# Routing eight tiles early and rearranging the edges of the experts' stage in a fused attention and mixture-of-experts kernel

## The edit

`choose` computes the expert of each token for a range of tiles: tiles 0 to 7 during attention (after the state step of t = 9), tiles 8 to 11 after it. TensorE adds the places of the first batch before the second is known. Tile numbers are multiplied by 128 in `tile_no`, so that one PSUM column sums the whole token number, with two matmuls for each tile in place of one. Inside expert 0 the transposes of `LATER[j]` stand ahead of the first product, and the cast of `win` stands at j = 4 instead of j = 7. In the last expert the first product of unit 7 stands behind the second product of unit 5. The last output leaves PSUM in two halves, and the first products of the dense stage take them half by half.

```diff
@@ constants
+    EARLY = NT - 4
@@
-        psPos = bank[:, 0, 0:NT * E].rearrange("p (t e) -> p t e", e=E)
-        psCnt = bank[:, 1, 0:E]
-        psId = bank[:, 2, 0:2 * NT].rearrange("p (v a) -> p v a", v=2)
+        psPos = bank[:, 1, 0:NT * E].rearrange("p (t e) -> p t e", e=E)
+        psCnt = bank[:, 3, 0:E]
+        psId = bank[:, 2, 0:NT]
@@ GpSimd, constants
-                        pool.iota(tile_no[:].rearrange("p (c b) a -> p b c a", b=B)[:, b], pattern=[[1, CH], [0, NT]],
-                                  base=b * CH, channel_multiplier=0, **f).then_inc(consts, 1)
+                        pool.iota(tile_no[:].rearrange("p (c b) a -> p b c a", b=B)[:, b], pattern=[[P, CH], [0, NT]],
+                                  base=b * CH * P, channel_multiplier=0, **f).then_inc(consts, 1)
@@ ScalarE and VectorE, expert()
-                    if j == (JT - 1 if first else 3):
+                    if j == (4 if first else 3):
@@ ScalarE, after the experts
-            y_out(JT * E, act.value_load(off_i[0:1, E - 1:E], min_val=0, max_val=N), (E - 1) % 2, E - 1)
+            off = act.value_load(off_i[0:1, E - 1:E], min_val=0, max_val=N)
+            ge(act, y_low_ready, E - 1)
+            act.wait_ge(last_half_done, 1)
+            act.copy(x2_h[:, k_halves[0], bass.ds(off, WIN)], psYs[(E - 1) % 2][:, k_halves[0]]).then_inc(last_half_high, 1)
+            act.wait_ge(second_done, JT * E)
+            act.copy(x2_h[:, k_halves[1], bass.ds(off, WIN)], psYs[(E - 1) % 2][:, k_halves[1]]).then_inc(y_high_ready, 1)
@@ VectorE
+            def choose(t0, t1, batch):
+
+                n = t1 - t0
+                ranks = rank_no[:, :].rearrange("p (a e) -> p a e", a=1).to_broadcast([P, n, E])
+                chosen = best[:, t0:t1].rearrange("p (t a) -> p t a", a=1).to_broadcast([P, n, E])
+                dve.wait_ge(logit_ready, t1)
+                dve.wait_ge(consts, 9)
+                dve.scalar_tensor_tensor(tied[:, t0:t1], logit_shift[:, t0:t1], 0.0, ranks, ALU.is_equal,
+                                         ALU.mult).then_inc(choice_step, 1)
+                dve.wait_ge(choice_step, 2 * batch + 1)
+                dve.tensor_reduce(best[:, t0:t1], tied[:, t0:t1], AX.X, ALU.max).then_inc(choice_step, 1)
+                dve.wait_ge(choice_step, 2 * batch + 2)
+                dve.tensor_tensor(one_hot_b[:, t0:t1], tied[:, t0:t1], chosen, ALU.is_equal).then_inc(one_hot_ready, 1)
+                dve.tensor_tensor(above_b[:, t0:t1], ranks, chosen, ALU.is_lt).then_inc(above_ready, 1)
+                dve.tensor_tensor(one_hot[:, t0:t1], tied[:, t0:t1], chosen, ALU.is_equal).then_inc(route_step, 1)
@@
+                if t == EARLY + 1:
+                    choose(0, EARLY, 0)
...
+            choose(EARLY, NT, 1)
@@
-            dve.tensor_copy(tokf[:], psId[:, 1]).then_inc(route_step, 1)
-            dve.wait_ge(route_step, 9)
-            dve.scalar_tensor_tensor(tokf[:], psId[:, 0], float(P), tokf[:], ALU.mult, ALU.add).then_inc(route_step, 1)
-            dve.wait_ge(route_step, 10)
-            dve.tensor_copy(tokid[:], tokf[:]).then_inc(tokid_ready, 1)
+            dve.tensor_copy(tokid[:], psId).then_inc(tokid_ready, 1)
@@ VectorE, after the experts: x2_l in two halves in the same way
...
@@ TensorE
-            keep_awake(pe, 6)
-            pe.wait_ge(one_hot_ready, 1)
...
+            def places(t0, t1, batch):
+
+                n = t1 - t0
+                pe.wait_ge(one_hot_ready, batch + 1)
+                pe.matmul(psPos[:, t0:t1, :], tri[:], one_hot_b[:, t0:t1], start=batch == 0, stop=True, skip_group_check=True)
+                for t in range(t0, min(t1, NT - 1)):
+                    pe.matmul(psPos[:, t + 1:NT, :], ones[:], one_hot_b[:, t:t + 1, :].to_broadcast([P, NT - 1 - t, E]),
                               start=False, stop=True, skip_group_check=True)
+                pe.wait_ge(above_ready, batch + 1)
+                for t in range(t0, t1):
+                    i = pe.matmul(psPos[:, :, :], ones[:], above_b[:, t:t + 1, :].to_broadcast([P, NT, E]),
+                                  start=False, stop=True, skip_group_check=True)
+                return i
+
+            places(0, EARLY, 0)
+            keep_awake(pe, 3)
+            places(EARLY, NT, 1).then_inc(places_done, 1)
@@
-                i = pe.matmul(psId, in_row[:, t], ids[:, t], start=t == 0, stop=t == NT - 1)
+                for v in range(2):
+                    i = pe.matmul(psId, in_row[:, t], ids[:, t, v], start=t == 0 and v == 0, stop=t == NT - 1 and v == 1)
@@ expert()
                 for j in range(JT):
+                    if first:
+                        turn(LATER[j])
                     if j + 2 < JT:
-                        first_product(off, j + 2, JT * e + j + 2)
+                        if not (last and j + 3 == JT):
+                            first_product(off, j + 2, JT * e + j + 2)
...
-                    if first:
-                        turn(LATER[j])
-                    second_product(j, JT * e + j, side)
+                    second_product(j, JT * e + j, side, tell_half=last and j == JT - 1)
+                    if last and j + 3 == JT:
+                        first_product(off, j + 2, JT * e + j + 2)
@@ before the dense stage
-            pe.wait_ge(y_high_ready, E)
...
+                pe.wait_ge(last_half_high, 1)
+                for k in range(KT):
+                    if k == KT // 2:
+                        pe.wait_ge(y_high_ready, E)
+                    for w in (win_h, win_l):
+                        pe.matmul(bank[:, 0, :], w[:, k, 0:P], x2_h[:, k, 0:CHUNK], start=w is win_h and k == 0, stop=False,
+                                  skip_group_check=True)
+                pe.wait_ge(last_half_low, 1)
+                pe.wait_ge(y_low_ready, E)
+                for k in range(KT):
+                    i = pe.matmul(bank[:, 0, :], win_h[:, k, 0:P], x2_l[:, k, 0:CHUNK], start=False, stop=k == KT - 1,
+                                  skip_group_check=True)
                 i.then_inc(hidden_done, 1)
```

More of the change, by code:

```diff
@@ L168, in decay_attention_moe_kernel @@
         ids = sb("ids", [P, NT, 2, NT], BF16, at=small_mem)
-        tokf = sb("tokf", [P, NT], at=small_mem)
         tri = sb("tri", [P, P], BF16, at=small_mem)
@@ L233, in decay_attention_moe_kernel @@
         gated = sem("gated")
+        choice_step = sem("choice_step")
         route_step = sem("route_step")
@@ L271, in decay_attention_moe_kernel @@
         hl_ready = sem("hl_ready")
+        last_half_done = sem("last_half_done")
+        last_half_high = sem("last_half_high")
+        last_half_low = sem("last_half_low")
         y_high_ready = sem("y_high_ready")
@@ L962, in _ @@
                     state_step(t)
+                if t == EARLY + 1:
+                    choose(0, EARLY, 0)
             gates(NT - 2)
             logits(NT - 1)
[L966 to L979, removed]
+            choose(EARLY, NT, 1)
             gates(NT - 1)
             counts, windows, ranks, slots, starts, owners = overflow_tables(dve)
-            dve.wait_ge(route_step, 3)
+            dve.wait_ge(route_step, 2)
             dve.wait_ge(places_done, 1)
             dve.tensor_tensor(place_of[:], psPos, one_hot[:], ALU.mult).then_inc(route_step, 1)
+            dve.wait_ge(route_step, 3)
+            dve.tensor_reduce(place_f[:], place_of[:], AX.X, ALU.add).then_inc(route_step, 1)
             dve.wait_ge(route_step, 4)
-            dve.tensor_reduce(place_f[:], place_of[:], AX.X, ALU.add).then_inc(route_step, 1)
-            dve.wait_ge(route_step, 5)
             dve.tensor_tensor(past_col[:], col0[:, :].rearrange("p (a e) -> p a e", a=1).to_broadcast([P, NT, NT + 1]),
@@ L992, in _ @@
                               ALU.is_le).then_inc(route_step, 1)
+            dve.wait_ge(route_step, 5)
+            dve.tensor_reduce(col[:], past_col[:, :, 1:], AX.X, ALU.add).then_inc(route_step, 1)
             dve.wait_ge(route_step, 6)
-            dve.tensor_reduce(col[:], past_col[:, :, 1:], AX.X, ALU.add).then_inc(route_step, 1)
-            dve.wait_ge(route_step, 7)
             dve.scalar_tensor_tensor(row[:], col[:], -float(P), place_f[:], ALU.mult, ALU.add).then_inc(row_ready, 1)
@@ L1008, in _ @@
             mark_rows(0, 4)
-            dve.wait_ge(route_step, 8)
+            dve.wait_ge(route_step, 7)
             dve.tensor_tensor(ids[:, :, 0], in_col[:], tile_no[:], ALU.mult)
@@ L1074, in _ @@
             n_ov = experts(dve, expert)
-            y_out(E, dve.value_load(off_i[0:1, E - 1:E], min_val=0, max_val=N), (E - 1) % 2)
+            off = dve.value_load(off_i[0:1, E - 1:E], min_val=0, max_val=N)
+            dve.wait_ge(last_half_high, 1)
+            dve.tensor_tensor(x2_l[:, k_halves[0], bass.ds(off, WIN)], psYs[(E - 1) % 2][:, k_halves[0]],
+                              x2_h[:, k_halves[0], bass.ds(off, WIN)].bitcast(F32), ALU.subtract).then_inc(last_half_low, 1)
+            dve.wait_ge(y_high_ready, E)
```

(15 more changed lines are left out.)

## What the kernel has to compute

```python
# attention: B=2, H=8, S=768, D=64, blocks of 64 with a decayed state
intra = einsum('bhic,bhjc->bhij', qb, kb) * Dmask;  intra = intra @ vb
inter = (qb * lam_pow) @ kv_state
kv_state = lam_block * kv_state + (kb * rev_pow).T @ vb
# experts: N=1536 tokens, D=512, E=8, F=1024
logits = x @ w_gate
expert_idx = argmax(logits, axis=1)
gate_w = softmax(logits)[arange(N), expert_idx]
for e in range(E):
    mask = expert_idx == e
    out[mask] = gate_w[mask, None] * (maximum(x[mask] @ w1[e], 0) @ w2[e])
# dense: d_ff = 2048
h = x @ w_in;  g = h - tanh(h);  return g @ w_out
```

## The kernel as it stood

| what | value |
|---|---|
| profiled execution, its own time | 537.62 us |
| its span in the trace | 535.8 us |
| mean granted TensorE clock | 0.992 |
| TensorE (PE) busy | 512.1 us, 96% |
| VectorE (DVE) busy | 361.6 us, 67% |
| ScalarE (ACT) busy | 262.6 us, 49% |
| GpSimd (POOL) busy | 318.2 us, 59% |
| chain that ended last, PE's share | 90% |
| granted clock from 113 to 114 us | 1.00 |
| granted clock from 114 to 115 us | 0.89 |
| granted clock from 115 to 118 us | 0.50 |
| granted clock from 118 to 119 us | 0.90 |
| granted clock from 119 to 120 us | 1.00 |

### Its profile

One profiled execution on the slowest core, in us unless ns is written; L12 is line 12 of the kernel. 1 busy time (PEld: TensorE's weight loads), 2 busy tenths in 40 slices (PEclk: granted clock), 3 DMA queues, 4 the chain that ended last, 5 costly groups with the idle time before them and its releaser, 6 DMA issues.

```text
span 535.8 us, 11128 instructions
## 1 busy us (share of the span) xinstructions
PE 512.1 (96%) x3994; PEld 456.1 (85%) x3995; DVE 361.6 (67%) x542; ACT 262.6 (49%) x485; POOL 318.2 (59%) x261
## 2 busy tenths in 40 slices
PE   5999979989999999999899999999999999999994
PEld 4999879989999999999788888888888888888883
DVE  7555455644546455445199999979987765998781
ACT  1344516556656656666364545454434343443431
POOL 4866057535455455454388989876855553875542
PEclk9999999989999999999999999999999999999998
DMA  8897648467687787775350000001100000100002
GB/s 319 274 302 235 196 119 269 145 222 227 202 235 207 224 235 195 235 231 164 126 209 1 2 0 1 1 0 40 39 2 1 1 0 0 60 20 2 0 1 78
DMA packets 32411, 64.57 MB, mean 121 GB/s; under 512 B 3696, under 2 KB 7792, under 8 KB 32368
## 3 DMA queue, kind: packets, MB, share of 16 engines
q1 hardware_dynamic: 30448, 57.71, 34.8%
q0 software_dynamic: 1920, 6.29, 3.6%
HBM read 57.69 MB, written 6.29 MB: 119 GB/s over the span
## 4 chain that ended last, share of the span: by engine, by line
PE 90%; DVE 3%; ACT 2%; DMA 2%; issue 1%; POOL 1%; SPq 0%; ACTq 0%; POOLq 0%; DVEq 0%
PE bank L321 27%; PE bank L323 26%; PE bank L322 26%; PE bank L1170 2%; PE bank L1145 2%; PE bank L1156 2%; PE bank L1191 1%; PE bank L1253 1%; PE bank L1182 1%; PE bank L1198 1%; DMA wst<-in_w_dram 1%; DMA x_sorted<-token_rows,tokid 1%; PE bank L1343 1%; POOL w_l L622 0%; POOL out_dram L663 0%
## 5 line engine op out<-in xcount | busy, mean ns | idle before, releaser
L622 POOL TENSOR_TENSOR w_l<-wst,w_h 128x512 fp32r<-128x512 f32 x64 | 87.1, 1361 | 85.0 <-ACT w_h L743 84.5
L671 POOL TENSOR_SCALAR big<-h_sq 128x512 uint8<-128x512 f32 x48 | 80.4, 1674 | 36.9 <-ACT h_sq L824 36.6
L685 POOL TENSOR_TENSOR g_l<-g,g_h 128x512 fp32r<-128x512 f32 x46 | 61.2, 1329 | 42.8 <-ACT g_h L834 42.8
L321 PE MATMUL bank<-xs_h,w_h 128*128 (+1 forms) x256 | 71.1, 278 | 5.0 <-DVE w_l L1025 3.4
L321 PE MATMUL bank<-wo_h,g_h 128*128 128x512 f32 x192 | 75.5, 393 | 0.1
L323 PE MATMUL bank<-wo_l,g_h 128*128 128x512 f32 x192 | 75.1, 391 | 0.0
L322 PE MATMUL bank<-wo_h,g_l 128*128 128x512 f32 x192 | 74.6, 389 | 0.0
L323 PE MATMUL bank<-x_l,win_h 128*128 128x512 f32 x188 | 74.3, 395 | 0.0
L321 PE MATMUL bank<-x_h,win_h 128*128 128x512 f32 x188 | 73.9, 393 | 0.0
L322 PE MATMUL bank<-x_h,win_l 128*128 128x512 f32 x188 | 73.7, 392 | 0.0
L321 PE MATMUL bank<-h_h,w_h 128*128 128x232 f32 x256 | 71.1, 278 | 0.7 <-POOL w_l L622 0.7
(11 more groups left out here) (151 smaller groups left out, 1106.7 us busy)
## 6 DMA issues: line engine op xcount, KB each, us to landing
wst<-in_w_dram SPq DMA_DIRECT2D x128, 256.0 KB
qk_in<-in_qk_t_dram SPq DMA_DIRECT2D x12, 512.0 KB, 6.0
kv_in<-in_kv_dram SPq DMA_DIRECT2D x12, 512.0 KB, 4.9
win<-in_w_in_dram SPq DMA_DIRECT2D x8, 512.0 KB, 5.0
wo<-in_w_out_dram SPq DMA_DIRECT2D x8, 512.0 KB, 7.8
token_rows<-x_sb SPq DMA_DIRECT2D x12, 256.0 KB, 4.5
x_sorted<-token_rows,tokid POOLq DMA_INDIRECT x12, 4.4
out_dram<-rows,tokid POOLq DMA_INDIRECT x12
```

Of the source, the lines that this page charges most:

```text
L321: pe.matmul(dst, lh, rh, start=start, stop=False, skip_group_check=True)
L622: pool.tensor_tensor(w2_l[:, j % STG], wst2[:, j % STG], w2_h[:, j % 2].bitcast(F32), ALU.subtract).then_inc(w2l_ready, 1)
L671: pool.tensor_scalar(big[:, f % 2], h_sq[:, f % 2], T * T, None, ALU.is_ge).then_inc(big_ready, 1)
L685: pool.tensor_tensor(g_l[:, f % 2], g[:, f % 2], g_h[:, f % 2].bitcast(F32), ALU.subtract).then_inc(gl_ready, 1)
```

## Measured

The edit saved 1.5% of the run time.

The changed kernel takes 529.7 us (median of 4 runs, 529.05 to 531.1) against 537.2 us: a ratio of 0.9848, with a 95% interval from 0.9816 to 0.988. That is 7.5 us less by the medians. The forecast was 529.4 us.

What follows compares the result with a forecast made beforehand. The prediction took TensorE to bound the experts' stage. Its terms, 4.2 + 0.8 (routing) + 1.9 (edges) + 0.9 (transposes) = 7.8 us, led from 537.2 to 529.4 us, range 527.3 to 532.2.

Steps and rivals of the forecast that it cites:

- the largest term: Start of expert 1: with expert 0's `win` cast at j = 4, TensorE's 2.50 us hole and the low clock go, about 4.2 us.
- The clock's part of it: Behind the hole at expert 1: sixteen matmuls spaced 0.21 us instead of 0.11, at granted clock 0.50, cost another 1.6 us.
- The end of the experts: Edges: the 0.7 us wait for the last `w2_l` disappears, the 1.2 us wait for the last output's copy shrinks; 1.9 us.
- The routing: Last choice to places: fewer matmuls left behind and narrower VectorE operations 0.6 us, token numbers summed in PSUM 0.2 us.
- The transposes: Expert 0, transposing before the first product: fills a 0.8 us wait for `w1_h`, part of 0.9 us near 103; counted 0.9 us.
- The strongest case against: First expert: earlier transposes wait about 2 us per gather pair, halving the clock; near 541 us; slower by over 0.5%: 0.02.

## Review

### Why the prediction was right

The time forecast, 529.4 us, was measured as 529.7. The mechanism of the largest term was right. That the sum came out within 0.3 us is in part luck: the recorded execution gained nothing in the routing, where 0.8 us were forecast, and 0.7 us more than forecast in the experts.

**The main cause: the load queue stood behind a wait.** In the kernel before, SyncE's queue held the weight loads of expert 1 back until ScalarE had cast the eighth of `win` of expert 0, at the end of that expert. Nothing left the queue from 99.85 to 108.59 us. TensorE then stood still for 2.50 us and came back at half the clock. The forecast priced this at 4.2 us (its two parts, 2.5 and 1.6 us, add up to 4.1). The changed kernel with only this cast put back took 535.1 us instead of 529.8; its experts took 4.8 us longer, 2.67 us of them a hole at the same place and 1.7 us the clock behind it. That the queue is the cause and not the cast: with the cast left at j = 7 and only the queue's wait changed, to the landing of the load before it, the old kernel took 533.8 us instead of 538.3, a ratio of 0.9901 (0.9868 to 0.9934), and the hole was gone.

**The clock's part of it.** The forecast counted 1.6 us for sixteen slow matmuls. They are not tied to the hole as firmly as it assumed. One kernel with the hole showed no low clock in its recorded execution. Of the eight recorded executions without the hole, five showed a low clock elsewhere, between 64 and 74 us; one of them is the profiled execution of the changed kernel, which lost 1.7 us of clock there, as much as the old kernel lost behind the hole. On the mean of executions the term still stands. Over 116 executions of kernels with the hole, 61 of the old kernel and 55 of five altered ones, the mean granted clock was 0.9926, and over 49 of kernels without it 0.9959. A difference of 0.0033 of some 530 us is 1.7 us at the full clock, an estimate. The mean also takes in the last microseconds, in which the clock is low but TensorE has no more work: a shortfall of about 0.7 to 2.3 us in recorded executions, which costs nothing and blurs the comparison. That the hole causes the difference is inferred from the two groups, not shown in one execution.

**The end of the experts.** The forecast counted 1.9 us for moving one product behind another and for copying the last output in two halves. Waits of 0.71 and 1.20 us became one of 0.20 us, which is 1.7 us. These two edits alone brought the old kernel a ratio of 0.9962 (0.9937 to 0.9986), 2.0 us.

**The routing.** The forecast counted 0.8 us for choosing the experts of eight tiles early and summing token numbers in one column. The stretch from the last logits to the token numbers was 6.95 us before and 5.91 to 5.93 us in the five recorded executions with this part in which the clock was full there; in the three in which it was low it took 6.6 to 7.0 us. In the profiled execution of the changed kernel most of the 40 matmuls behind it ran at half the clock, and the first product started at 78.53 us as against 78.55 us before. With the routing part alone the clock was full there, and the first product came at 77.45 us. How much of it the median holds can't be told from these runs: that part alone had a ratio of 0.9973 (0.9944 to 1.0003).

**The transposes.** The forecast counted 0.9 us, the waits of 0.8 and 0.9 us less something for late gathers. This term was wrong in its kind: it is worth nothing measurable alone and more than forecast beside the early cast. The move alone brought the old kernel nothing that can be measured (0.996 to 1.0009): by the trace it took away 1.67 us of waits for weights and brought on one of 1.24 us for a gathered tile. In the changed kernel undoing it costs 2.1 us. The two edits in expert 0 are not a sum, as the forecast took them: the early cast alone enlarges the wait for `w_l` at the last sorted tile from 0.91 to 1.41 us and adds one of 0.23 us for `h_l`, and the transposes, moved forward, take both away, with the wait near 82 us. In their place a wait for a gathered tile of 0.16 us stood in one recorded execution of the changed kernel and of 0.99 us in the other. The cast alone gained 3.3 us by the ratio, 2.6 us by the medians and 3.9 us in the experts of its trace. The experts of the changed kernel gained 7.7 us, of which 1.7 us belong to their end; the forecast had 7.0 us for all three parts.

**The strongest case against** was that the earlier transposes wait for gathers so long that the clock drops. The waits came, up to 1.24 us, and in no recorded execution did the clock fall behind them.

### What to carry to other kernels

A queue that issues in order makes every wait on it a wait of everything behind it. Look for the gap in the queue's own timeline, some microseconds ahead of the engine's hole, and ask whether the wait must be for the consumer or only for the load before it. With the wait moved to the load before, the old kernel's experts gained 4.8 us by the trace; with the consumer moved earlier, 3.9 us, since its work then delayed other products by 0.7 us. No run put the moved wait into the changed kernel.

Price two edits in one stage together: here an edit that moved 1 us of work on a helper engine forward cost 0.7 us of waits, and these went with a reordering that alone had brought nothing measurable.

Where one execution is profiled, compare stretches between fixed points at the same granted clock before laying a microsecond to an edit.

### What the runs showed of the hardware

The granted clock stood at one of its two levels, 2.4 or 1.2 GHz. Values between them, as 0.71 or 0.58, are microseconds in which it changed: in windows of 0.3 us the 0.71 from 70 to 71 us is 1.00 up to 70.4, 0.53 up to 70.7 and 0.50 behind. The Trainium skill has this in "TensorE: Matmul & The Clock Gate", section "What's actually happening", where the ratio is said to be binary; the traces agree.

Between 60 and 130 us, 10 of the 14 recorded executions have one stretch of low clock and none has two. It lay at 64 to 70 us in four, at 70 to 74 us in one, and at 112 to 120 us in five. The same kernel had it at 70 to 74 us in one execution and at 64 to 68 us in another. What came before it differed. Ahead of 112 to 120 us it was a standstill of 2.4 to 2.7 us ahead of expert 1. Ahead of 64 to 70 us TensorE had stood idle for 0.27 and 0.67 to 0.68 us at the last tile of attention, ahead of 70 to 74 us for 0.68, 0.24 and 0.25 us between the small matmuls of the routing. The same gaps stand in executions in which the clock stayed full behind them, and a standstill of 2.52 us was followed by no low clock in one execution. What decides between them stays open. The same section says that the count of matmuls at the low clock at a kernel's start varies between runs of one kernel. What varies here is where in the kernel a later stretch of low clock lies. Outside 60 to 130 us no recorded execution has a low clock while TensorE has work.
